# Reordering the seven products of an upward step in the second expert layer

**Profile.** The page is one execution under the profiler, slowest core; times in us unless marked ns, Lnnn a source line. Parts: engine busy times, 40 slices in busy tenths (PEclk is TensorE's granted clock), DMA queues, the critical chain, the costliest instruction groups (busy, mean ns, idle before and its releaser), DMA issues.

```text
span 883.7 us, 17662 instructions
## 1 busy us (share of the span) xinstructions
PE 877.1 (99%) x6633; PEld 869.1 (98%) x6633; DVE 611.0 (69%) x1284; ACT 455.9 (52%) x1102; POOL 349.4 (40%) x348
## 2 busy tenths in 40 slices
PE   9999999999999999999999999999999999999998
PEld 8899999999999999999999999999999999999998
DVE  6677437657557376375564768875778899999983
ACT  6776444543534535445335547775677844444440
POOL 7888368778778677597562000000000000000000
PEclk9999999999999999999999999999999999999999
DMA  7765462443432523432204227447579854444431
GB/s 199 201 185 160 92 156 69 118 119 72 116 94 56 126 73 86 123 86 48 63 1 123 72 75 226 158 165 255 215 242 300 256 162 144 144 143 137 129 118 48
DMA packets 121972, 118.28 MB, mean 134 GB/s; under 512 B 40992, under 2 KB 101920, under 8 KB 121888
## 3 DMA queue, kind: packets, MB, share of 16 engines
q1 hardware_dynamic: 121728, 117.01, 45.3%
q10 hardware_dynamic: 160, 0.15, 0.0%
HBM read 78.97 MB, written 38.15 MB: 133 GB/s over the span
## 4 chain that ended last, share of the span: by engine, by line
PE 93%; DMA 3%; DVE 2%; SPq 1%; issue 1%; ACT 0%; POOL 0%; DVEq 0%; POOLq 0%; ACTq 0%
PE pY L1181 23%; PE pH L1176 21%; PE pY L1305 10%; PE pY L1276 7%; PE pH L1305 4%; PE pS L991 4%; PE pH L1276 3%; PE pO L1305 3%; PE pO L1276 3%; PE pS L1305 3%; PE pS L1276 2%; PE pS L994 2%; PE pO L1061 1%; PE pH L1142 1%; DMA w_out_sums<-w_early 1%; DMA w_early<-w_out 1%
## 5 line engine op out<-in xcount | busy, mean ns | idle before, releaser
L1181 PE MATMUL pY<-g_hl,w_hl 128*128 128x288 f32 x1536 | 234.9, 298 | 0.1
L1176 PE MATMUL pH<-x_hl,w_hl 128*128 128x288 f32 x1428 | 212.7, 297 | 0.0
L1181 PEld LDWEIGHTS pY<-g_hl,w_hl 128*128 128x128 f32 x1536 | 211.5, 189 | 1.1 <-issue 0.3
L1176 PEld LDWEIGHTS pH<-x_hl,w_hl 128*128 128x128 f32 x1428 | 196.4, 189 | 0.2 <-DVE act L1788 0.2
L537 POOL TENSOR_TENSOR g_hl<-act,g_hl 128x288 fp32r<-128x288 f32 x112 | 90.8, 811 | 98.0 <-ACT g_hl L1343 98.0
L1788 DVE SCALAR_TENSOR_TENSOR act<-act,pH 128x288 f32<-128x288 f32 x128 | 57.4, 449 | 71.1 <-ACT act L1397 70.4
L1343 ACT ACTIVATE g_hl<-act 128x288 fp32r<-128x288 f32 x128 | 56.8, 444 | 90.0 <-DVE act L1788 89.8
L1397 ACT ACTIVATE act<-pH 128x288 f32<-128x288 f32 x128 | 52.9, 414 | 88.8 <-PE pH L1176 79.2
L1305 PE MATMUL pY<-w_hl,g_hl 128*128 128x256 f32 x720 | 97.3, 283 | 0.0
L2331 POOL TENSOR_TENSOR weighted<-p_rows,v_loc 128x896 f32<-128x896 f32 x54 | 91.3, 1693 | 4.4 <-issue 2.9
L1305 PEld LDWEIGHTS pY<-w_hl,g_hl 128*128 128x128 f32 x720 | 91.3, 192 | 0.0
(11 more groups left out here) (234 smaller groups left out, 1517.0 us busy)
## 6 DMA issues: line engine op xcount, KB each, us to landing
g_loaded<-g_scratch SPq DMA_DIRECT2D x36, 512.0 KB, 3.7
vd_f<-vp SPq DMA_DIRECT2D x64, 144.0 KB
g_scratch<-g_even SPq DMA_DIRECT2D x24, 384.0 KB, 3.9
g_scratch<-g_odd SPq DMA_DIRECT2D x24, 384.0 KB, 3.0
qk_f<-qk SPq DMA_DIRECT2D x31, 292.0 KB, 3.4
v_loc<-vp SPq DMA_DIRECT2D x24, 240.0 KB, 4.9
score_bands<-act SPq DMA_DIRECT2D x42, 114.8 KB, 2.4
x_scratch<-y_sb SPq DMA_DIRECT2D x8, 576.0 KB, 3.8
```

Of the source, the lines that this page charges most:

```text
L1176: last = pe.matmul(pH[:, f % 2, 0:T1], w_in(wp, f)[:, c, :], x1[:, par, mp, c, :], start=c + n == 0, stop=c == C - 1 and n == 2)
L1181: last = pe.matmul(pY[:, c, 0:T1], w_out(wp, f)[:, c * P:(c + 1) * P], g_hl[:, f % RING, mp, 0:T1], start=f + n == 0, stop=f == NF - 1 and ...
```

**Old kernel.**

| | before |
|---|---|
| median of 3 runs | 884.74 us |
| profiled execution, its own time | 885.55 us |
| its span in the trace | 883.7 us |
| TensorE (PE) busy | 877.1 us, 99% |
| VectorE (DVE) busy | 611.0 us, 69% |
| ScalarE (ACT) busy | 455.9 us, 52% |
| share of TensorE in the chain that ended last | 93% |
| granted TensorE clock, all 40 slices | 9 (90% or more of full speed) |

**Task.**

```
x  = attention(q, k, v)            # 4 x 576 rows, 512 wide: pooled part + local band
x  = silu(x @ w1_in) @ w1_out      # first layer, 512 -> 2048 -> 512
h  = x @ w2_in                     # second layer, upward:   2304 x 512 times 512 x 2048
g  = s * max(h, 0)**2 + b
out = g @ w2_out                   # second layer, downward: 2304 x 2048 times 2048 x 512
```

**Change tried.** The order of products on TensorE in step n becomes P5, P1 of n, P4 of step n - 2, P2 of n, P7 of step n - 1, P3, P6 of n; it was P5, P1 of n, P7 of n - 1, P2, P3 of n, P4 of n - 1, P6 of n. VectorE in a step goes c12, square, place "b", c11, scale of n - 2, c22, place "c"; it was c12, scale, square, "b", c22, c11, "c". ScalarE takes the ReLUs and the square of the odd block two steps behind. The early sums go to every second step, 6 to 20, in "b" (in "c" of step 18); some later factors change place or step, and the low halves of downward group 1 go behind the last step. The order of the transfers' queue follows.

```diff
-    W_RAW_HIGH_AT[_k + 10, "d"] = W_SUM_HIGH_AT[_k + 10, "d"] = _k
-    W_RAW_LOW_AT[_k + 11, "b"] = W_SUM_LOW_AT[_k + 11, "c" if _k < PAIRS + IN_STEPS - 1 else "b"] = _k
+    W_RAW_HIGH_AT[_k + 11, "c"] = W_SUM_HIGH_AT[_k + 11, "c"] = _k
+    W_RAW_LOW_AT[_k + 11, "c"] = W_SUM_LOW_AT[_k + 11, "c"] = _k
-W_EARLY_AT = [(n, "c") for n in (6, 9, 11, 12, 13, 14, 17, 20)]
+W_EARLY_AT = [(n, "c" if n == 18 else "b") for n in range(6, 6 + 2 * PAIRS, 2)]
-G_SUMS_AT = {(18, "b"): 0, (21, "c"): 1, (22, "c"): 2}
-G_RAW_HIGH_AT, G_SUM_HIGH_AT = {(18, "b"): 0, (23, "c"): 1}, {(18, "c"): 0, (23, "c"): 1}
-G_RAW_LOW_AT, G_SUM_LOW_AT = {(18, "c"): 0, (23, "c"): 1}, {(19, "b"): 0, (23, "c"): 1}
+G_SUMS_AT = {(18, "b"): 0, (21, "b"): 1, (22, "b"): 2}
+G_RAW_HIGH_AT, G_SUM_HIGH_AT = {(18, "b"): 0, (23, "d"): 1}, {(18, "c"): 0, (23, "d"): 1}
+G_RAW_LOW_AT, G_SUM_LOW_AT = {(18, "c"): 0}, {(19, "b"): 0}
-X_HIGH_AT = {..., (0, "b"): (5,), (0, "c"): (6,)}
+X_HIGH_AT = {..., (0, "b"): (5,), (0, "d"): (6,)}
 X_LOW_AT = {(-1, "b"): (0,), (-1, "c"): (1, 2), (0, "b"): (3,), (0, "c"): (4, 5), (1, "b"): (6,)}
...
@@ tensor
                 for n in range(1, STEPS):
                     for r in (5, 1):
                         up2(n, r)
+                    if n >= 2:
+                        up2(n - 2, 4)
+                    up2(n, 2)
                     up2(n - 1, 7)
-                    for r in (2, 3):
+                    for r in (3, 6):
                         up2(n, r)
-                    up2(n - 1, 4)
-                    up2(n, 6)
+                up2(STEPS - 2, 4)
                 for r in DORDER[:3]:
                     down2(0, 0, r)
                 up2(STEPS - 1, 7)
...
@@ scalar, up_step(n)
                     keep_p5(n)
+                    if n >= 2:
+                        relu_c22(n - 2)
                     factors("b")
                     keep_p1(n)
                         scale_even(n - 1)
-                        relu_c22(n - 1)
+                    if n >= 2:
+                        relu_c21(n - 2)
+                        square_odd(n - 2)
                     factors("c")
                     keep_p53(n)
-                        relu_c21(n - 1)
-                        square_odd(n - 1)
                     factors("d")
...
@@ vector, up_step(n)
                         make_c12(n - 1)
-                    if n >= 2:
-                        scale_odd(n - 2)
                         square_even(n - 1)
                     factors("b")
-                        make_c22(n - 1)
                     make_c11(n)
+                    if n >= 2:
+                        scale_odd(n - 2)
+                    if n >= 1:
+                        make_c22(n - 1)
                     factors("c")
...
                 make_c12(STEPS - 1)
+                g_low_raw(1)
+                make_c22(STEPS - 1)
+                g_low_sums(1)
                 g_low_raw(2)
-                make_c22(STEPS - 1)
                 g_low_sums(2)
```

More of the change, by code:

```diff
@@ L178 @@
 for _k in range(PAIRS, PAIRS + IN_STEPS):
-    W_RAW_HIGH_AT[_k + 10, "d"] = W_SUM_HIGH_AT[_k + 10, "d"] = _k
-    W_RAW_LOW_AT[_k + 11, "b"] = W_SUM_LOW_AT[_k + 11, "c" if _k < PAIRS + IN_STEPS - 1 else "b"] = _k
-W_EARLY_AT = [(n, "c") for n in (6, 9, 11, 12, 13, 14, 17, 20)]
-G_SUMS_AT = {(18, "b"): 0, (21, "c"): 1, (22, "c"): 2}
-G_RAW_HIGH_AT, G_SUM_HIGH_AT = {(18, "b"): 0, (23, "c"): 1}, {(18, "c"): 0, (23, "c"): 1}
-G_RAW_LOW_AT, G_SUM_LOW_AT = {(18, "c"): 0, (23, "c"): 1}, {(19, "b"): 0, (23, "c"): 1}
+    W_RAW_HIGH_AT[_k + 11, "c"] = W_SUM_HIGH_AT[_k + 11, "c"] = _k
+    W_RAW_LOW_AT[_k + 11, "c"] = W_SUM_LOW_AT[_k + 11, "c"] = _k
+W_EARLY_AT = [(n, "c" if n == 18 else "b") for n in range(6, 6 + 2 * PAIRS, 2)]
+W_EARLY_STEPS = [n for n, _ in W_EARLY_AT]
+G_SUMS_AT = {(18, "b"): 0, (21, "b"): 1, (22, "b"): 2}
+G_RAW_HIGH_AT, G_SUM_HIGH_AT = {(18, "b"): 0, (23, "d"): 1}, {(18, "c"): 0, (23, "d"): 1}
+G_RAW_LOW_AT, G_SUM_LOW_AT = {(18, "c"): 0}, {(19, "b"): 0}
 W_OVER = [((i + 1) * SEVEN * 4 * P - 1) // (16 * P) for i in range(PAIRS)]
 X_SUMS_AT = {(-3, "b"): 0, (-3, "c"): 1, (-2, "b"): 2, (-2, "c"): 3}
-X_HIGH_AT = {(-2, "d"): (0,), (-1, "b"): (1,), (-1, "c"): (2, 3), (-1, "d"): (4,), (0, "b"): (5,), (0, "c"): (6,)}
+X_HIGH_AT = {(-2, "d"): (0,), (-1, "b"): (1,), (-1, "c"): (2, 3), (-1, "d"): (4,), (0, "b"): (5,), (0, "d"): (6,)}
 X_LOW_AT = {(-1, "b"): (0,), (-1, "c"): (1, 2), (0, "b"): (3,), (0, "c"): (4, 5), (1, "b"): (6,)}
@@ L920, in _ @@
                         load_factors(PAIRS - 4 + n)
-                    if n >= 2:
-                        store_odd(n - 2)
-                    if (n - 1, "c") in W_EARLY_AT and W_EARLY_AT.index((n - 1, "c")) + 1 < len(W_EARLY_AT):
-                        load_early(W_EARLY_AT.index((n - 1, "c")) + 1)
+                    if n - 1 in W_EARLY_STEPS[:-1]:
+                        load_early(W_EARLY_STEPS.index(n - 1) + 1)
                     for t in range(1, NU):
@@ L931, in _ @@
                         store_even(n - 1)
+                    if n >= STEPS - PAIRS + 2:
+                        load_factors(n - 2 - STEPS + 2 * PAIRS)
                     if n == 5:
                         load_early(0)
-                    if (n, "c") in W_EARLY_AT:
-                        store_early(W_EARLY_AT.index((n, "c")))
+                    if n in W_EARLY_STEPS:
+                        store_early(W_EARLY_STEPS.index(n))
+                    if n >= 2:
+                        store_odd(n - 2)
                     if n in (18, 19):
                         load_group(n - 17)
-                    if n > STEPS - PAIRS:
-                        load_factors(n - 1 - STEPS + 2 * PAIRS)
+                load_factors(2 * PAIRS - 2)
                 load_group(3)
@@ L1654, in up_step @@
                 def up_step(n):
-                    own, behind = n < STEPS, 1 <= n <= STEPS
                     def factors(place):
@@ L1669, in factors @@
                             g_sum_high(G_SUM_HIGH_AT[n, place])
[L1671 to L1674, removed]
+                    keep_p5(n)
+                    if n >= 2:
+                        relu_c22(n - 2)
+                    factors("b")
+                    keep_p1(n)
                     if n == 0:
                         y_out1(N1 - 1)
-                    if behind:
+                    else:
                         scale_even(n - 1)
-                        relu_c22(n - 1)
+                    if n >= 2:
+                        relu_c21(n - 2)
+                        square_odd(n - 2)
                     factors("c")
-                    if own:
-                        keep_p53(n)
-                    if behind:
-                        relu_c21(n - 1)
-                        square_odd(n - 1)
+                    keep_p53(n)
                     factors("d")
@@ L1694, in _ @@
                 w_sum_high(PAIRS + IN_STEPS)
-                relu_c22(STEPS - 1)
-                relu_c21(STEPS - 1)
-                square_odd(STEPS - 1)
+                for n in (STEPS - 2, STEPS - 1):
+                    relu_c22(n)
+                    relu_c21(n)
+                    square_odd(n)
                 for g in range(3, GROUPS2):
@@ L2187, in factors @@
                             g_sums(G_SUMS_AT[n, place])
-                    if behind:
+                    if n >= 1:
                         make_c12(n - 1)
+                        square_even(n - 1)
+                    factors("b")
+                    make_c11(n)
                     if n >= 2:
                         scale_odd(n - 2)
[L2193 to L2196, removed]
+                    if n >= 1:
                         make_c22(n - 1)
-                    if own:
-                        make_c11(n)
                     factors("c")
```

**Effect.** Change in run time: +0.81%.

The changed kernel took 891.4 us (median of 4 runs, 890.07 to 892.92) against 885.05 us for the kernel before (median of 4: the three runs of before and one more): slower, ratio 1.0081, 95% interval 1.0066 to 1.0096. The two medians alone stand at 1.0072.

The account below looks back on a forecast made before the run. TensorE was taken to bound the upward steps, a product every 1.04 us, so the change only adds or removes waits. -2.6 + 2.5 + 0.5, about +0.4 us, gave 885.1 us, range 883.2 to 887.2.

Parts of the forecast that it names:

- the gain: Upward steps: TensorE's three waits of P7 for c12 all go, 1.77 + 3 x 0.28, about 2.6 us saved.
- P6's x factor made too late in steps 8 and 16: First step of a token tile: P6 waits for its low half behind c22, 1.2 to 1.4 us, two tiles about 2.5.
- steps 2 to 8: Forecast for steps 2 to 5: ScalarE's weight factors wait for VectorE's sums, these for c22; 0.5 us may be lost.
- turn to the downward products: No term in the sum; downward products appear only in a condition for slower than 886.5 us; slower 0.28.
- the low halves of group 1 starving these products: Downward products: group 1's later low halves starve them, one of two ways to slower than 886.5 us; slower 0.28.
- the slack estimate: Both queues' slack hides more than allowed, P6 waits only 0.7 us twice: 882.8 us; faster 0.18.

**Why the prediction was wrong.**

It said 885.1 us, no change that counts, with 883.2 to 887.2 as range; the kernel took 891.4 us against 885.05, 6.35 us more. The cause is two new groups of waits of TensorE that outweigh the gain: P6 for its x factor at the start of a token tile (2.8 us came back when that factor alone was made earlier), and P4 for c22 at the turn from the upward to the downward products (5.5 us lost in the trace, 3.9 of them without the slow matmuls that only this execution had). The sum had the gain right, made the first group 0.9 us too small and left the second out.

| term | predicted | measured in the trace |
|---|---|---|
| P7's waits for c12 removed | -2.6 us | -2.9 us |
| P6's x factor made too late in steps 8 and 16 | +2.5 us | +3.4 us |
| steps 2 to 8 | +0.5 us | +1.4 us |
| step 21 | 0 | +0.3 us |
| turn to the downward products | 0 | +5.5 us, 1.6 of them slow matmuls of that execution |

**The gain was right.** Between P6 of one step and P7 that needs its c12 stand four products now instead of two, 2.08 us more, and c12 had lacked 1.05 us at most. The three waits (1.8 us idle; 2.6 us lost with the restarts, and 0.3 more in a gap too short for the list) disappeared.

**P6's factor was the largest cause that one edit removes, and was foreseen.** VectorE makes c22 behind P7, which became the fifth product, and the half that P6 needs only after c22; P6 waited 1.65 and 1.19 us. With that half alone put ahead of c11 the kernel took 888.57 us: 2.8 us of the 6.35 us came back, and 2.9 us when the same was done on top of three odd buffers. The prediction put 2.5 us there; the trace has 3.4.

**The step that failed is the turn, which was priced at nothing.** The prediction spoke of it only as a way in which the downward products might starve. Three things met there:

- From step 19 on, VectorE and ScalarE hang on each other in one chain: c12, square, scale, ReLU, square, scale, c22, and then 2.08 us of low halves of the downward weights, which the change put into one place, right ahead of the next c12. That chain took 7.09 us a step in the trace, against 7.28 us of TensorE. It stood 1.6 us behind TensorE in step 20 and 3.5 us in step 21, where ScalarE had waited 1.67 us for a weight load and VectorE 2.04 us for the odd block's store, and still 2.9 us in step 23, so P4 of step 22 waited 0.85 us for c22. Without the wait for the store, with three odd buffers, the lag in step 23 was the same. With these halves in the next step's waiting place instead, on top of three odd buffers and P6's earlier factor, c12 was 0.8 us late in step 23 instead of 2.5 and P4's wait there went. The time went from 887.36 to 886.49 us, which is within the scatter; the trace shows a shorter lag, but a gain in time is not shown.
- With two odd buffers the last c22 needs the store of two steps before. That store took about 6 us in both kernels (median 6.0 before and 5.7 after), each time behind 3 x 128 KB and 512 KB of weights. What the change took away is the room for it. Before, the scale that feeds the store ended 8.9 us ahead of the c22 (690.63 and 699.49); after, it ended at 698.42 and the c22's product, P7, at 702.7. The store took 6.44 us from issue to landing; c22 waited 3.15 us and TensorE 2.27 us. With the store ahead of the weights it landed in 3.1 us (median) and no c22 waited for it, but the weights came late and the kernel took 894.68 us. The Trainium skill, page "DMA: Bandwidth & Descriptors", section "Queues, rings and completion order", states a rule on landing: a transfer's semaphore step lands only after every earlier write of the same DMA engine. The 3.1 us ahead of the weights and 5.7 us behind them fit it, but no run here separates that rule from plain sharing of bandwidth. With three odd buffers no c22 waited for a store, yet the time fell only to 890.23 us.
- P4 of step 22 now runs behind P6 of the last step instead of ahead of it, and the transfer of downward group 3 stands in the queue behind a load of weights that waits for this P4. Before, the transfer went out 2.3 us behind the start of that P6 (697.81 for 695.52); with three odd buffers, P6's factor early and the weight halves moved it was 4.4 us (698.47 for 694.06). In the changed kernel this is hidden, because TensorE itself is late. Once the odd store's wait is taken away, VectorE waits 2.5 us for this transfer, and the downward products wait 1.4 us for VectorE, which is busy over 90% of the time there, and lose 1.9 us. So three odd buffers gave 1.2 us only: of the 4.1 us that P4's last wait cost in the trace, 1.6 us were slow matmuls of that one execution, and 1.9 us came back in the downward products. The prediction named another way, the low halves of group 1 starving these products. They were done at 698.04, just before the queue had issued the last of the weights (698.23), so in that trace the weights came last. This is read from traces; no run moved the load.

**The step sum of the first steps was too small.** In steps 2 to 5 ScalarE's weight factors wait for VectorE's sums, and these stand behind c22, which waits for ScalarE: a loop that is longer than the step. In the trace c12 starts at 542.08, 550.35 and 558.63, 8.28 us apart against a step of 7.28. The prediction saw it and allowed 0.5 us; 1.4 us were lost, in steps 5 to 8. No run changed this loop.

**What the slack estimate got wrong** is, as far as its text shows, that it went engine by engine: both engines have free time in every step, but one block's work passes back and forth between them, so the chain's length counts, not either engine's sum. VectorE's 69% and ScalarE's 52% of busy time do not show it.

**What stays open.** With three edits together (P6's factor ahead of c11, three odd buffers, the weight halves in the next step) the kernel took 886.49 us against 884.36 us of the kernel before in the same session, still 2.1 us more. The trace accounts for 1.0 us of that (3.8 us lost on TensorE against 2.9, spans of 884.7 and 883.7 us); where the rest lies was not traced, and single executions differ by more (884.85 to 887.89 us). Three edits were not tried: letting the load of group 3 go ahead of the load of weights, putting group 1's low halves back into the last step, and repairing steps 5 to 8.

**What to carry to other kernels.**

When an order is changed to give one result more time, write down for every other result where its inputs now come from and how long the whole chain between the engines is in a step; a chain that takes 7.1 of 7.3 us keeps most of a delay to the end. Look at the last steps apart: there the work moved out of the loop, the stores of a short ring and the loads for the next stage meet. Removing one wait is worth its full length only if no other wait was hidden behind it.

**What the hardware showed.**

Behind 2.27 us without matmuls TensorE's granted clock fell to a mean of 0.57 over 4 us, that is, part of the time at the lower of its two levels, 1.2 GHz, and six matmuls took 2.09 us instead of 1.32. In the run with P6's factor ahead of c11 the same followed an idle time of 1.80 us at the same place, while the 1.65 us of step 8 left the clock at 1.00. The Trainium skill, page "TensorE: Matmul & The Clock Gate", section "What's actually happening", has the clock gate at two levels only. The trace agrees as far as it goes: the 2.09 us are a little under twice the 1.20 us that the six take without a wait.
